# The way into the output product: sums of the first group, rests of the weights in two parts, two products in banks of their own

## What was changed

The order of the seven blocks of the output weights is changed so that B11, B21, T1, T2 lie together. ScalarE makes their high parts in three pieces, the first before GpSimd's sums are done. VectorE makes the rests in two parts: blocks 0 to 3, and later blocks 4 to 6, with the last two chunks' second parts behind both first parts. Sums and rests of the first group's activations are moved: T1 and T3 to quad NQ - 3, T2 first in quad NQ - 2, the first high part and rest to the end of quad NQ - 4, B22's sum to behind the quads. `value1` stands behind the first part of the rests, the second part follows it. GpSimd forms T2 before T3. In the last group, T4 and B22 go to banks of their own, and two more additions take what the old banks hold.

```diff
-O_AT = {B11: 0, B21: 1, B22: 2, T1: 3, T2: 4, T3: 5, T4: 6}
+O_AT = {B11: 0, B21: 1, T1: 2, T2: 3, T3: 4, T4: 5, B22: 6}
+O_HI = ((slice(0, 2), 0), (slice(2, 4), 2), (slice(4, 7), 4))
+O_LO = (slice(0, 4), slice(4, 7))
+O_LO_ORDER = [(n, part) for n in range(CB // 2 - 2) for part in range(2)]
+O_LO_ORDER += [(CB // 2 - 2, 0), (CB // 2 - 1, 0), (CB // 2 - 2, 1), (CB // 2 - 1, 1)]
+        OBANK_END = (bank[0], bank[1])
...
 (GpSimd, w3_sums)
-                nc.gpsimd.tensor_tensor(t3, b22, b12, ALU.subtract).then_inc(w3_sum, 1)
                 pool.wait_ge(w3_sum, 4 * n + 1)
                 nc.gpsimd.tensor_tensor(t2, b22, t1, ALU.subtract).then_inc(w3_sum, 1)
-                pool.wait_ge(w3_sum, 4 * n + 3)
+                nc.gpsimd.tensor_tensor(t3, b22, b12, ALU.subtract).then_inc(w3_sum, 1)
+                pool.wait_ge(w3_sum, 4 * n + 2)
                 nc.gpsimd.tensor_tensor(t4, b21, t2, ALU.subtract).then_inc(w3_sum, 1)
...
 (ScalarE, w3_split)
-                act.wait_ge(w3_sum, 4 * (n + 1))
-                for half in range(2):
-                    nc.scalar.activation(flat(OW[j][:, 0], half), flat(OW32[j][:, 1], half), ACT.Copy).then_inc(w3_hi, 1)
+                for blocks, sums in O_HI:
+                    if sums:
+                        act.wait_ge(w3_sum, 4 * n + sums)
+                    else:
+                        act.wait_ge(w3_raw, 48 * (n + 1))
+                    nc.scalar.activation(OW[j][:, 0, blocks], OW32[j][:, 1, blocks], ACT.Copy).then_inc(w3_hi, 1)
...
 (ScalarE, the quads)
+                if q == NQ - 1:
+                    oa_split(2)
+                    oa_split(3)
                 if q > NQ - 5:
                     w3_split(q - NQ + 5)
-                if q == NQ - 2:
-                    oa_split(0)
-                if q == NQ - 1:
-                    oa_split(2)
                 silu1(q)
...
+                if q == NQ - 4:
+                    oa_split(0)
                 if q == NQ - 2:
                     oa_split(1)
-                if q == NQ - 1:
-                    oa_split(3)
             oa_split(4)
+            w3_split(GQ - 1)
             oa_split(5)
-            w3_split(GQ - 1)
...
 (VectorE, w3_split)
+            def w3_split(n, part):
+                j, blocks = O_CHUNKS[n], O_LO[part]
+                dve.wait_ge(w3_hi, len(O_HI) * n + part + 2)
+                dve.wait_ge(w3_sum, 4 * (n + 1))
+                nc.vector.tensor_tensor(OW[j][:, 1, blocks], OW32[j][:, 1, blocks], f(OW[j][:, 0, blocks]), ALU.subtract)\
+                  .then_inc(w3_lo, 1)
...
 (VectorE, the quads)
                 if q == W3_FIRST + 2:
-                    w3_split(0)
-                if q > NQ - 5:
-                    w3_split(q - NQ + 5)
-                if q == NQ - 2:
+                    w3_split(0, 0)
+                    w3_split(0, 1)
+                if q == NQ - 3:
                     oa_sums(0, T1)
                     oa_sums(0, T3)
-                    oa_split(0)
+                if q == NQ - 2:
                     oa_sums(0, T2)
                 if q == NQ - 1:
                     oa_split(2)
+                    oa_split(3)
+                if q > NQ - 5:
+                    w3_split(q - NQ + 5, 0)
                 if q:
                     value1(q - 1)
+                if NQ - 5 < q < NQ - 1:
+                    w3_split(q - NQ + 5, 1)
+                if q:
                     gate2(q - 1)
                 value2(q)
...
+                if q == NQ - 4:
+                    oa_split(0)
                 if q == NQ - 2:
                     oa_split(1)
-                if q == NQ - 1:
-                    oa_split(3)
-                    oa_sums(0, B22)
-            oa_split(4)
             value1(NQ - 1)
             gate2(NQ - 1)
-            w3_split(GQ - 1)
+            w3_split(GQ - 1, 0)
+            w3_split(GQ - 2, 1)
+            oa_split(4)
+            w3_split(GQ - 1, 1)
...
 (VectorE, the output groups)
+                if g == NG - 1:
+                    nc.vector.tensor_tensor(block_o(g, 1, 0), block_o(g, 1, 0), OBANK[g % 2][1][:, 0:QC], ALU.add).then_inc(o_end, 1)
+                    nc.vector.tensor_tensor(block_o(g, 0, 1), block_o(g, 0, 1), OBANK[g % 2][2][:, 0:QC], ALU.add).then_inc(o_end, 1)
...
+                        if p == B22:
+                            oa_sums(0, B22)
                         oa_split(p)
...
 (TensorE, product_o)
-                opens = i in (B11, T2, T1) and chunks[0] == O_CHUNKS[0]
+                ends = g == NG - 1 and i in (T4, B22)
+                opens = (i in (B11, T2, T1) or ends) and chunks[0] == O_CHUNKS[0]
                 ps = {B11: first, B21: first, T1: third, B22: third}.get(i, second)[:, 0:QC]
+                if ends:
+                    ps = OBANK_END[i - T4][:, 0:QC]
+                    pe.wait_ge(val1_done, NQ)
+                    pe.wait_ge(gate2_done, NQ)
...
-                if i == T4:
+                if i == T4 and not ends:
                     pe.wait_ge(ou3_done, g + 1)
-                if i == B22:
+                if i == B22 and not ends:
                     pe.wait_ge(o22_done, g + 1)
                 for j in chunks:
                     if g == 0:
-                        pe.wait_ge(w3_lo, 2 * (O_CHUNKS.index(j) + 1))
+                        part = 0 if i in (B11, B21, T1, T2) else 1
+                        pe.wait_ge(w3_lo, O_LO_ORDER.index((O_CHUNKS.index(j), part)) + 1)
```

More of the change, by code:

```diff
@@ L461, in build @@
         o11_done, o12_done, o21_done, o22_done = sem("o11_done"), sem("o12_done"), sem("o21_done"), sem("o22_done")
+        o_end = sem("o_end")
         out_st = [[sem(f"out{half}_st{i}") for i in range(O_SETS)] for half in range(2)]
@@ L729, in load_w3 @@
                 sp.dma_start(OW32[j][:, 1, 0], wB_d[j, :, cols:cols + QC]).then_inc(w3_raw, 16)
-                sp.dma_start(OW32[j][:, 1, 1:3], wB_d[j + GQ, :, cols:cols + 2 * QC].rearrange("p (i n) -> p i n", i=2))\
+                sp.dma_start(OW32[j][:, 1, O_AT[B21]:7:O_AT[B22] - O_AT[B21]], wB_d[j + GQ, :, cols:cols + 2 * QC].rearrange("p (i n) -> p i n", i=2))\
                   .then_inc(w3_raw, 16)
@@ L988, in w3_sums @@
             def w3_sums(n):
-                b11, b21, b22, t1, t2, t3, t4 = (OW32[O_CHUNKS[n]][:, 1, i] for i in range(7))
+                b11, b21, b22, t1, t2, t3, t4 = (OW32[O_CHUNKS[n]][:, 1, O_AT[i]] for i in (B11, B21, B22, T1, T2, T3, T4))
                 b12 = A21[0][:, :]
@@ L1687, in o_22 @@
                 nc.vector.tensor_tensor(block_o(g, 1, 1), block_o(g, 1, 1), OBANK[g % 2][2][:, 0:QC], ALU.add).then_inc(o22_done, 1)
+                if g == NG - 1:
+                    nc.vector.tensor_tensor(block_o(g, 1, 0), block_o(g, 1, 0), OBANK[g % 2][1][:, 0:QC], ALU.add).then_inc(o_end, 1)
+                    nc.vector.tensor_tensor(block_o(g, 0, 1), block_o(g, 0, 1), OBANK[g % 2][2][:, 0:QC], ALU.add).then_inc(o_end, 1)
             def o_21(g):
                 dve.wait_ge(mo_done, prod_o(g, T4))
-                nc.vector.tensor_tensor(block_o(g, 1, 0), block_o(g, 1, 0), OBANK[g % 2][1][:, 0:QC], ALU.add).then_inc(o21_done, 1)
+                ps = OBANK[g % 2][1]
+                if g == NG - 1:
+                    dve.wait_ge(o_end, 1)
+                    ps = OBANK_END[0]
+                nc.vector.tensor_tensor(block_o(g, 1, 0), block_o(g, 1, 0), ps[:, 0:QC], ALU.add).then_inc(o21_done, 1)
             def o_12(g):
@@ L1697, in o_12 @@
                 dve.wait_ge(ou2_done, g + 1)
-                nc.vector.tensor_tensor(block_o(g, 0, 1), block_o(g, 0, 1), OBANK[g % 2][2][:, 0:QC], ALU.add).then_inc(o12_done, 1)
+                ps = OBANK[g % 2][2]
+                if g == NG - 1:
+                    dve.wait_ge(o_end, 2)
+                    ps = OBANK_END[1]
+                nc.vector.tensor_tensor(block_o(g, 0, 1), block_o(g, 0, 1), ps[:, 0:QC], ALU.add).then_inc(o12_done, 1)
             for n in range(NG + 1):
```

## What the kernel has to compute

```python
def _moe2_ref(x, w_gate, w_val, w_out, rms_g):
    rms = np.sqrt(np.mean(x * x, axis=-1, keepdims=True) + 1e-06)
    xn = x / rms * rms_g
    g = xn @ w_gate                      # 4608 x 512 @ 512 x 1536
    silu = g * (1.0 / (1.0 + np.exp(-g)))
    val = xn @ w_val
    return (silu * val @ w_out)          # 4608 x 1536 @ 1536 x 512
```

## Where the time went without the edit

| | |
|---|---|
| time, median of 3 | 1684.65 us (1684.44 to 1685.2) |
| profiled execution | 1685.14 us, span 1683.4 us |
| PE busy | 1654.7 us, 98% |
| DVE, ACT, POOL busy | 69%, 36%, 35% |
| granted clock, mean | 0.997 |

### Its profile

One profiled execution on the slowest core, in us unless ns is written; L12 is line 12 of the kernel. 1 busy time (PEld: TensorE's weight loads), 2 busy tenths in 40 slices (PEclk: granted clock), 3 DMA queues, 4 the chain that ended last, 5 costly groups with the idle time before them and its releaser, 6 DMA issues.

```text
span 1683.4 us, 26375 instructions
## 1 busy us (share of the span) xinstructions
PE 1654.7 (98%) x9926; PEld 1511.5 (90%) x9926; DVE 1160.1 (69%) x1747; ACT 613.5 (36%) x1050; POOL 589.4 (35%) x470
## 2 busy tenths in 40 slices
PE   7999999999999999999999999999999999999999
PEld 6999999999988888888888988988998978999998
DVE  6687667767576778887776565546555558877775
ACT  5544334333232333333333333323333334444432
POOL 3554323332102224342246744556455543000000
PEclk9999999999999999999999999999999999999999
DMA  7675545544462454344342322232231244434441
GB/s 251 212 233 173 168 158 190 172 159 156 147 220 83 125 171 123 113 121 128 114 140 79 110 91 106 89 129 85 107 100 59 102 135 153 145 129 151 150 138 51
DMA packets 150974, 230.06 MB, mean 137 GB/s; under 512 B 11840, under 2 KB 74304, under 8 KB 150848
## 3 DMA queue, kind: packets, MB, share of 16 engines
q1 hardware_dynamic: 150848, 228.38, 41.3%
HBM read 143.39 MB, written 84.93 MB: 136 GB/s over the span
## 4 chain that ended last, share of the span: by engine, by line
PE 88%; DVE 5%; POOL 3%; issue 1%; DMA 1%; ACT 1%; SPq 0%; POOLq 0%; DVEq 0%; ACTq 0%
PE bank L1769 14%; PE bank L1771 14%; PE bank L1770 14%; PE bank L1855 7%; PE bank L1857 7%; PE bank L1856 7%; PE bank L1939 5%; PE bank L1940 5%; PE bank L1941 5%; PE bank L1743 2%; PE bank L1762 2%; DVE TAR L1414 1%; PE bank L1758 1%; DMA h_scratch<-hb 1%; PE bank L1790 1%
## 5 line engine op out<-in xcount | busy, mean ns | idle before, releaser
L1769 PE MATMUL bank<-TR,SW 128*128 128x512 f32 (+1 forms) x840 | 309.5, 368 | 2.7 <-DVE group L1575 2.2
L1770 PE MATMUL bank<-TR,SW 128*128 128x512 f32 (+1 forms) x840 | 309.3, 368 | 0.0
L1771 PE MATMUL bank<-TR,SW 128*128 128x512 f32 (+1 forms) x840 | 309.3, 368 | 0.0
L1769 PE MATMUL bank<-TAR,SA 128*128 128x288 f32 x784 | 250.3, 319 | 4.7 <-DVE TAR L1414 3.0
L1770 PE MATMUL bank<-TAR,SA 128*128 128x288 f32 x784 | 231.1, 295 | 0.0
L1771 PE MATMUL bank<-TAR,SA 128*128 128x288 f32 x784 | 230.6, 294 | 0.0
L1855 PE MATMUL bank<-GH,W 128*128 128x512 f32 x576 | 224.4, 389 | 1.9 <-DVE GH L1434 1.9
L1856 PE MATMUL bank<-GH,W 128*128 128x512 f32 x576 | 224.2, 389 | 0.0
L1857 PE MATMUL bank<-GH,W 128*128 128x512 f32 x576 | 224.2, 389 | 0.0
L1939 PE MATMUL bank<-SW,OA 128*128 128x256 f32 x630 | 178.9, 284 | 3.2 <-DVE SW L1601 3.2
L1125 ACT ACTIVATE GH<-g 128x512 fp32r<-128x512 f32 x144 | 91.2, 634 | 244.6 <-DVE g L1429 158.5
(11 more groups left out here) (174 smaller groups left out, 3337.9 us busy)
## 6 DMA issues: line engine op xcount, KB each, us to landing
h_scratch<-hb SPq DMA_DIRECT2D x128, 288.0 KB, 2.7
hst<-h_scratch SPq DMA_DIRECT2D x144, 256.0 KB, 2.7
araw<-a_scratch SPq DMA_DIRECT2D x18, 1536.0 KB, 6.7
a_scratch<-group SPq DMA_DIRECT2D x72, 256.0 KB, 2.0
xst<-xn_scratch SPq DMA_DIRECT2D x10, 1024.0 KB, 5.1
xn_scratch<-x SPq DMA_DIRECT2D x9, 1024.0 KB, 5.4
a_scratch<-group SPq DMA_DIRECT2D x48, 192.0 KB, 1.9
out<-ost SPq DMA_DIRECT2D x36, 256.0 KB, 2.0
```

Of the source, the lines that this page charges most:

```text
L1769: nc.tensor.matmul(ps[:, 0:w], w_hi[:, cc], x_hi[:, c], start=opens and c == 0, stop=False, skip_group_check=True)
L1770: nc.tensor.matmul(ps[:, 0:w], w_lo[:, cc], x_hi[:, c], start=False, stop=False, skip_group_check=True)
L1771: last = nc.tensor.matmul(ps[:, 0:w], w_hi[:, cc], x_lo[:, c], start=False, stop=c == 1, skip_group_check=True)
```

## Expected

TensorE's few stalls at the way into the output product, with clock falls, were taken to set the end: 9.4 + 0.8 - 2.9 = 7.3 us saved, so 1677.3 us, between 1674.5 and 1681.5 us.

## Measured

The edit hardly moved the run time (-0.21%).

| | before | changed |
|---|---|---|
| time, median of 12 | 1685.12 us | 1681.98 us (1680.55 to 1683.58) |
| ratio to before | | 0.9979, 95% interval 0.9971 to 0.9986 |
| span of the profiled execution | 1683.4 us | 1679.4 us |
| TensorE's idle time shown from 1360 us to the end | 6.0 us in 3 stalls | 4.4 us in 2 stalls |
| falls of the granted clock behind them | 2 | 1 |

A forecast was written before the change was run, and what follows sets the result against it.

The forecast's parts named there:

- 10.2 us won: Way into the output product and very end: stalls and clock falls of about 9.4 us, plus 0.8 us at the end.
- 2.9 us lost: Ahead of group 1: the amount taken off for a new stall of about 2 us, perhaps with a clock fall.
- What bounds the way in: Way into the output product: TensorE works without gaps, so the few places where it stands still set the end.
- the first stall: TensorE at 1388.93, 2.25 us for VectorE's value sum: goes, as sums and an OA rest move a quad earlier.
- The second stall of 3.17 us: TensorE at 1410.71, waiting for the weights' rests: goes, with only their first part, about 1.2 us, ahead of TensorE.
- A new stall of about 2 us ahead of group 1's first product: VectorE's rest comes at 1410.2, TensorE wants it at 1408.2; 2.9 us taken for it.
- the way to the slower side: Four quads' value sums wait for GpSimd sums doubled to 1.45 us: costs 16.4 us, about 1691 us; slower: chance 0.03.
- Perhaps with another fall of the clock: Behind the new stall before group 1: the granted clock may fall again; earlier falls cost 1.6 us each.
- The end banks, 0.8 us: Very end: the T4 product's wait of 0.61 us for a sum, 0.8 us with neighbours, goes with its own bank.

## Review

### Why the prediction was wrong

The main cause of the measured outcome: the change removes the two large stalls of TensorE at the way into the output product, each with a fall of its clock, and the wait at the end, about 10 us together as forecast. But TensorE then arrives earlier than VectorE's queue can serve it, and about 6.4 us come back as two new stalls (1.35 and 3.03 us of idle time, 0.2 us of restart each) and one fall of the clock (1.6 us). VectorE's queue was late because two rests in it stood still behind GpSimd's last two products (2.1 us) and because a sum moved into it brought a wait for ScalarE (0.91 us). The spans are 4.0 us apart, the medians 3.1 us. Forecast were 10.2 us won and 2.9 us lost.

- **What bounds the way in, and that the first stall goes with its fall: right.** VectorE's value sum was forecast to come forward from 1388.20 to about 1382.6 us and came at 1383.42; the stall of 2.25 us is gone and the clock stays at 1.00 there. Both parts of the change are needed for it. With the activations' moves alone the kernel took 1685.87 us (ratio 1.0002): the weights' rests, 2.09 us whole, still stood ahead of the sum, and seven stalls are in its trace; with the weights' part alone it took 1683.93 us (0.9989), with eight stalls left.
- **The second stall of 3.17 us goes, since only the rests' first part stands ahead of TensorE: right.** TensorE no longer waits for the rests there.
- **A new stall of about 2 us ahead of group 1's first product: the mechanism was right, and this is the term that was mis-sized.** It was set at 2.9 us with a part of the clock's fall; stalls and fall came to 6.4 us. The forecast had the rest that frees TensorE ready by 1410.2 us; it was ready by 1412.8, 2.6 us late, while TensorE's own time was right: less the stall at T3 (below) it came at about 1408.2, as forecast. Two things in VectorE's queue were left out.
  - **GpSimd's last two products held up two of VectorE's rests, 2.1 us.** The rests of 1024 and 768 columns took 4.22 us together; with the products cut to 8 columns, which leaves their work out, they took 2.09 us, and group 1's first rest was ready 1.5 us earlier, counted from a common point ahead of the change (0.45 us more went into a wait for its load). With the products kept whole but put behind that rest, the pair took 2.10 us and the kernel 1680.79 us. A load landing in the same stretch was not the cause: it was there with the products cut as well (DMA busy 0.92 from 1400 to 1404 us, against 0.83). The forecast used such slowing only for GpSimd's sums, in the way to the slower side, and counted the rests at their undisturbed length. The trace of before already had it: a rest of OA took 2.03 us at 1410.49 us, beside a product of GpSimd, and 0.95 us elsewhere.
  - **The sum for B22, moved behind the quads, made VectorE wait 0.91 us** for ScalarE's high part of that sum. The trace of before had such a wait too, 0.91 us at 1418.42 us, where a sum's rest also follows the sum at once. With the sum back in the last quad this wait is gone, though the rests start later, and the kernel took 1679.60 us, ratio 0.9965 to before against 0.9979; its clock did not fall, which is the larger part of that gain.
- **A stall at the first group's T3: missed.** 1.35 us. T3 waits for an addition (`o_u2`) that stood behind five rests in VectorE's queue. It went away once the two rests were short again, but that alone did not bring group 1 forward by as much: TensorE then stood 3.10 us ahead of group 1 instead of 3.03. Moving the addition was not tried.
- **"Perhaps with another fall of the clock", counted as half: it came whole**, 1.6 us.
- **The end banks, 0.8 us: right by the trace.** The wait of 0.61 us at the last group's T4 is gone. The part was not timed alone, but its size is in the traces: the last 101 matmuls start within 12.00 us in the five kernels with these banks and within 12.83 or 12.84 us in the three without.
- **The way to the slower side, sums of GpSimd doubled in four quads: in part.** In one quad three of four sums took 1.4 us instead of 0.74, but the value sums still came in time. Nor was this wait new: in the kernel before, the rests ahead of the value sum already needed all four sums, through ScalarE's high parts.

With the products cut and the sum back, both at once, the kernel took 1677.43 us: the forecast time is reached once the two costs that it left out are gone. The loss at the entry is then 2.4 us (2.0 us of idle time, two restarts, no fall of the clock) where 2.9 us were forecast. That kernel leaves work out, so the time is no goal for a kernel that does all of it.

The Trainium skill, "SBUF — State Buffer", section "Who interferes with whom", says that a VectorE instruction with two inputs in SBUF contends with a GpSimd instruction that reads SBUF, that the port pair they share is an exclusive lock, and that the order of issue decides which of them waits. By that rule each rest starts only when its product ends, and the changed kernel's trace agrees within 0.3 us: the product that began at 1400.02 us ended at 1401.33, and the rest issued at 1400.17 ended 1.0 us after that, where it takes 1.2 us undisturbed; the next product (from 1402.28 us) ended at 1403.57, and its rest (from 1402.33 us) 0.8 us later, where it takes 0.95 us undisturbed. The same section says that DMA does not contend with a compute engine, which the run with the cut products bears out: its rests were short with the load landing beside them.

### What to carry to other kernels

Once a stall is taken away, lay out the queue of the engine that served it up to the next few things that TensorE asks for, in its new order and with its slots against GpSimd's, and take the later of the two engines' times at each: the gain is what is left at the last of them, and here over half of it went back. Where a wait can't be removed, several short ones can cost less than one long one: here 3.9 us of idle time in four pieces left the clock up, and 4.4 us in two pieces, one of them of 3.03 us, brought it down for another 1.6 us. A duration read at one place in a trace need not hold at another: here a rest took 0.95 us, and 2.06 us beside a product of GpSimd. A part of a change that brings nothing alone (the activations' moves: 0 us) may still be needed for the whole.

### What the runs showed of the hardware

- VectorE and GpSimd kept each other out both ways, by who came first. VectorE's rests of 1024 and 768 columns took 2.16 and 2.06 us instead of 1.23 and 0.95 beside a product of GpSimd that had begun before them, and GpSimd's sums of 256 columns took 1.4 us instead of 0.74 beside VectorE's rests. VectorE's additions with one input in PSUM kept their 0.68 us, and GpSimd's product beside them its 1.30 us:

```profile
1394.44 0.68 DVE L1592 TENSOR_TENSOR group<-group,bank 128x512 f32<-128x512 f32 x1
```

```profile
1394.60 1.30 POOL L1013 TENSOR_TENSOR group<-group,group 128x512 f32<-128x512 f32 x1 [2.00 <-DVE group L1584]
```

- The granted clock fell to 0.50, the lower of its two levels (1.2 of 2.4 GHz), with six stalls between 1300 us and the last matmul, in the traces of the kernels before and changed and of the six variants: those with 2.25, 2.88, 2.92, 3.03, 3.10 and 3.17 us of idle time. There it did not fall with any of the shorter ones, the longest of which was 2.14 us, nor where 3.9 us of idle time lay in four pieces within 12 us. Each of these falls lasted about 3.4 us, with matmuls of 256 columns every 0.21 instead of 0.12 us. The length of the wait alone does not decide it, though: near the start of the kernel before, where matmuls are short and waits frequent, the clock fell behind only 1.96 us of idle time (0.57 and 0.58 in the two stretches from 18 to 22 us), and behind the first wait of all kernels, 5.4 to 5.6 us long, it was 1.00.
- The idle time that the profile shows ahead of a matmul understates the stall by about 0.2 us: in the changed kernel, between the starts at 1405.79 and 1407.42 us, lie 1.63 us, of which 0.12 are the usual distance and 1.35 are shown as idle.
